# Transposing the attention's output on VectorE by 32x32 blocks instead of on TensorE

**Profile.** The page is one execution under the profiler, slowest core; times in us unless marked ns, Lnnn a source line. Parts: engine busy times, 40 slices in busy tenths (PEclk is TensorE's granted clock), DMA queues, the critical chain, the costliest instruction groups (busy, mean ns, idle before and its releaser), DMA issues.

```text
span 673.7 us, 13138 instructions
## 1 busy us (share of the span) xinstructions
PE 664.1 (99%) x5158; PEld 642.7 (95%) x5158; DVE 384.3 (57%) x546; ACT 243.1 (36%) x508; POOL 143.5 (21%) x135
## 2 busy tenths in 40 slices
PE   7999999999999999999999999999999999999997
PEld 6899999999999999999999999999999999999997
DVE  7868766414644732445572331312886866866865
ACT  3565433323333422323332221121453543543533
POOL 6631242401322231122242234061020000000000
PEclk9799999999999999999999999999999999999999
DMA  7595523105122210512211254130013203200102
GB/s 174 145 242 151 127 51 92 37 1 165 37 67 53 73 36 10 168 48 59 59 49 36 87 219 147 39 118 1 1 70 142 71 1 140 71 1 1 70 1 72
DMA packets 51789, 52.77 MB, mean 78 GB/s; under 512 B 4272, under 2 KB 46512, under 8 KB 51728
## 3 DMA queue, kind: packets, MB, share of 16 engines
q1 hardware_dynamic: 50816, 48.78, 24.0%
q0 software_dynamic: 912, 3.16, 1.6%
HBM read 37.76 MB, written 14.16 MB: 77 GB/s over the span
## 4 chain that ended last, share of the span: by engine, by line
PE 96%; DVE 1%; ACT 1%; DMA 0%; SPq 0%; issue 0%; POOL 0%; DVEq 0%; POOLq 0%
PE bank L518 82%; PE bank L538 4%; PE bank L568 3%; PE bank L557 2%; PE bank L575 2%; PE bank L547 2%; PE bank L616 1%; DMA f_raw<-in_f_t 0%; SPq L289 0%; DVE conv_acc L1251 0%; DVE w_tok_l L1060 0%; ACT w_tok_h L803 0%; POOL k_raw L461 0%; DVE inv_p L1014 0%; DVE p_sb L1007 0%
## 5 line engine op out<-in xcount | busy, mean ns | idle before, releaser
L1137 DVE SCALAR_TENSOR_TENSOR h_l<-bank,h_h 128x384 fp32r<-128x384 f32 x96 | 52.4, 550 | 167.2 <-ACT h_h L885 167.2
L885 ACT ACTIVATE h_h<-bank 128x384 fp32r<-128x384 f32 x96 | 47.2, 491 | 190.8 <-PE bank L518 190.8
L518 PE MATMUL bank<-h_h,w_ch_h 128*128 128x384 f32 x288 | 100.4, 349 | 0.0
L518 PE MATMUL bank<-h_h,w_ch_l 128*128 128x384 f32 x288 | 96.6, 335 | 0.0
L518 PE MATMUL bank<-u_h,w_ch_l 128*128 128x384 f32 x288 | 96.4, 335 | 0.0
L518 PE MATMUL bank<-u_l,w_ch_h 128*128 128x384 f32 x288 | 96.3, 334 | 0.0
L518 PE MATMUL bank<-u_h,w_ch_h 128*128 128x384 f32 x288 | 96.3, 334 | 0.0
L457 POOL TENSOR_TENSOR q_sc<-q_raw,p_sb 128x512 f32<-128x512 f32 x24 | 30.9, 1287 | 174.0 <-DVE p_sb L1007 171.5
L518 PE MATMUL bank<-h_l,w_ch_h 128*128 128x384 f32 x288 | 65.5, 335 | 0.0
L1251 DVE SCALAR_TENSOR_TENSOR conv_acc<-h_sb,conv_sb,conv_acc 128x768 f32<-128x768 f32 x62 | 63.8, 1029 | 2.2
L518 PE MATMUL bank<-w_out_h,g_h 128*128 128x384 f32 x192 | 64.3, 335 | 0.1
(11 more groups left out here) (121 smaller groups left out, 1202.9 us busy)
## 6 DMA issues: line engine op xcount, KB each, us to landing
f_raw<-in_f_t SPq DMA_DIRECT2D x48, 96.0 KB, 2.7
q_raw<-in_q_t SPq DMA_DIRECT2D x48, 96.0 KB, 2.6
k_raw<-in_k_t SPq DMA_DIRECT2D x48, 96.0 KB, 2.6
v_nat<-in_v_rows SPq DMA_DIRECT2D x24, 192.0 KB, 2.7
stage<-in_moe_w_ch SPq DMA_DIRECT2D x6, 768.0 KB, 5.3
z_scratch_h<-stage SPq DMA_DIRECT2D x24, 192.0 KB, 1.9
z_scratch_l<-z_out SPq DMA_DIRECT2D x24, 192.0 KB, 1.9
z_h<-z_scratch_h SPq DMA_DIRECT2D x4, 1152.0 KB, 5.4
```

The source lines that it names most:

```text
L518: mm = pe.matmul(dst, stationary(a), moving(c), start=start and n == 0, stop=stop and n == len(parts_) - 1, **kw)
L885: act.activation(h2_hl[0][n % 2][:, :], mix[3 + n % 2][:, 0:HALF], ACT.Relu).then_inc(h2_hi, 1)
L1137: dve.scalar_tensor_tensor(h2_hl[1][n % 2][:, :], mix[3 + n % 2][:, 0:HALF], 0.0, h2_hl[0][n % 2][:, :].bitcast(F32), ALU.max, ALU.subtrac ...
```

**Starting point.**

| what | value |
|---|---|
| median of the runs | 673.65 us |
| span of the profiled execution | 673.7 us |
| PE (TensorE matmul) busy | 664.1 us, 99% |
| PEld (weight load) busy | 642.7 us, 95% |
| DVE (VectorE) busy | 384.3 us, 57% |
| ACT (ScalarE) busy | 243.1 us, 36% |
| POOL (GpSimd) busy | 143.5 us, 21% |
| chain that ended last, by engine | PE 96%, DVE 1%, ACT 1% |
| transposing matmuls of x (line 616) | 72, 270 to 273 ns each |

**Computes.**

```python
f = sigmoid(f_logit)
for t in range(S):                              # attention
    state = f[:, :, t, :, None] * state + einsum('bhd,bhe->bhde', k[:, :, t], v[:, :, t])
    y[:, :, t] = einsum('bhd,bhde->bhe', q[:, :, t], state)
x = y.transpose(0, 2, 1, 3).reshape(B, S, H * D)
xt = x.transpose(0, 2, 1)
h = maximum(xt @ w_tok1, 0) @ w_tok2            # token mixing
u = x + h.transpose(0, 2, 1)
z = u + maximum(u @ w_ch1, 0) @ w_ch2           # channel mixing
h = maximum(z @ w_in, 0)                        # gated MLP
out = (h * sigmoid(conv(h, conv_w))) @ w_out    # conv: 3 taps along the sequence
```

**Modification.** For batches 1 to 3 the attention output is turned by VectorE: 32 instructions a batch, each transposing the 32x32 blocks of 32 partitions x 288 elements into a tile `x_turned`. They are placed in slots 13 (4), 14 (8), 16 (4), 21 (4), 22 (8) and 23 (4) of the batch before. TensorE leaves its transposes out and starts the bank with the first product. VectorE adds the bank to `x_turned` in place, ScalarE rounds that sum, and VectorE subtracts as before. Batch 0 stays as it was. Some tiles are moved in SBUF to make room, the recurrence (taken only when the flag says so) turns its output too, and loads that waited for `u_ps` at the end now wait for `u_lo`.

```diff
+        for n, half, i in ((13, 0, 0), (14, 0, 1), (14, 0, 2), (16, 0, 3), (21, 1, 0), (22, 1, 1), (22, 1, 2), (23, 1, 3)):
+            SLOTS[n].append(("turn_x", (half, i)))
         VERDICT = (("judge_p", 0), ("judge_y", 0), ("count", 0), ("flag", 0))
         for n, stage_ in zip((NIT - 4, NIT - 3, NIT - 2, NIT - 1), VERDICT):
             SLOTS[n].append(stage_)
...
     TensorE, tokens(b)
                     if i == 5:
-                        wait(pe, u_lo, NU * b + 1)
-                    for c in range(HCH):
+                        if is_first(b):
+                            wait(pe, u_lo, 1)
+                        else:
+                            wait(pe, u_sum, NU * (b - 1) + 1)
+                    for c in range(HCH if is_first(b) else 0):
                         pe.matmul(dst[:, c * P:(c + 1) * P], x_full[:, half * HCH + c, d * P:(d + 1) * P],
                                   ident[:, :], start=c == 0, stop=False, is_transpose=True, skip_group_check=True)
...
-                                         False, parts is LOWS_STATIONARY and j == TK - 1, parts, skip_group_check=True)
+                                         not is_first(b) and parts is TOPS_STATIONARY and j == 0,
+                                         parts is LOWS_STATIONARY and j == TK - 1, parts, skip_group_check=True)
...
     TensorE, channels1(b, n)
-                if n in (0, 1):
-                    wait(pe, u_lo, NU * b + 4 + n)
+                if n in (0, 1) and is_first(b):
+                    wait(pe, u_lo, 4 + n)
+                elif n in (0, 1):
+                    wait(pe, u_sum, NU * (b - 1) + 4 + n)
...
     ScalarE, mixed(b)
-                    wait(act, u_ps, NU * b + i + 1)
-                    act.activation(u_hl[0][:, d, half * HALF:(half + 1) * HALF],
-                                   mix[TOK2_BANK[i]][:, 0:HALF], ACT.Copy).then_inc(u_hi, 1)
+                    if is_first(b):
+                        wait(act, u_ps, i + 1)
+                        src = mix[TOK2_BANK[i]][:, 0:HALF]
+                    else:
+                        wait(act, u_sum, NU * (b - 1) + i + 1)
+                        src = x_turned[half][:, d, :]
+                    act.activation(u_hl[0][:, d, half * HALF:(half + 1) * HALF], src, ACT.Copy).then_inc(u_hi, 1)
...
     VectorE, slot(b, what, c)
+                if what == "turn_x":
+                    half, i = c
+                    wait(dve, x_kept, NCH * b + (half + 1) * HCH)
+                    turn(b, half, i, turned)
...
+            def turn(b, half, i, signal):
+
+                for q in range(P // 32):
+                    src = x_full[32 * i:32 * (i + 1), half * HCH:(half + 1) * HCH, :].rearrange(
+                        "p c (k d) -> p c k d", k=KD)[:, :, :, 32 * q:32 * (q + 1)]
+                    to = x_turned[half][32 * q:32 * (q + 1), :, :].rearrange(
+                        "p k (c s) -> p c k s", c=HCH)[:, :, :, 32 * i:32 * (i + 1)]
+                    dve.transpose(to, src).then_inc(signal, 1)
...
     VectorE, mixed(b, nxt)
-                for i in range(NU):
-                    half, d = divmod(i, KD)
+                if not is_first(b):
+                    wait(dve, turned, NTURN * b)
+                for i in range(NU + 1):
+                    if i < NU and not is_first(b):
+                        half, d = divmod(i, KD)
+                        wait(dve, u_ps, NU * b + i + 1)
+                        dve.tensor_tensor(x_turned[half][:, d, :], mix[TOK2_BANK[i]][:, 0:HALF], x_turned[half][:, d, :],
+                                          ALU.add).then_inc(u_sum, 1)
+                    if i == 0:
+                        continue
+                    half, d = divmod(i - 1, KD)
                     at = slice(half * HALF, (half + 1) * HALF)
-                    wait(dve, u_hi, NU * b + i + 1)
-                    dve.tensor_tensor(u_hl[1][:, d, at], mix[TOK2_BANK[i]][:, 0:HALF],
-                                      u_hl[0][:, d, at].bitcast(F32), ALU.subtract).then_inc(u_lo, 1)
+                    full = mix[TOK2_BANK[i - 1]][:, 0:HALF] if is_first(b) else x_turned[half][:, d, :]
+                    wait(dve, u_hi, NU * b + i)
+                    dve.tensor_tensor(u_hl[1][:, d, at], full, u_hl[0][:, d, at].bitcast(F32),
+                                      ALU.subtract).then_inc(u_lo, 1)
```

More of the change, by code:

```diff
@@ L100, in build @@
         state = sb("state", [P, NPR, D], F32, early)
+        p_ends = sb("p_ends", [P, NCH, NPR], F32, early)
+        y_sum = sb("y_sum", [P, NCH], F32, early)
+        verdict = sb("verdict", [P, NCH + 2], F32, early)
+        r_kv = sb("r_kv", [P, NPR, D], F32, early)
         sb("unused_h1", [P, (h1_end - nc.sbuf_base) // 4], F32, early)
@@ L112, in build @@
         decay = sb("decay", [P, NPR * P + 1], F32, early)
-        p_ends = sb("p_ends", [P, NCH, NPR], F32, early)
-        y_sum = sb("y_sum", [P, NCH], F32, early)
         state_blocks = sb("state_blocks", [P, NPR, 2 * D], F32, early)
-        verdict = sb("verdict", [P, NCH + 2], F32, early)
         fast_ok = sb("fast_ok", [1, 1], I32, early)
@@ L121, in build @@
         redone = sb("redone", [P, 1], F32, early)
+        x_turned = [stage[1][:, 0:KD * HALF].rearrange("p (k s) -> p k s", k=KD),
+                    sb("x_turned1", [P, KD, HALF], F32, early)]
         chunked = ExitStack()
@@ L132, in build @@
         r_y = sb("r_y", [P, NPR, TG], F32, recur)
-        r_kv = sb("r_kv", [P, NPR, D], F32, recur)
         r_state = sb("r_state", [P, NPR, D], F32, recur)
@@ L188, in build @@
         h1_ps, h1_hi, h1_lo = sem("h1_ps"), sem("h1_hi"), sem("h1_lo")
+        turned, u_sum = sem("turned"), sem("u_sum")
         u_ps, u_hi, u_lo = sem("u_ps"), sem("u_hi"), sem("u_lo")
@@ L248, in build @@
                 SLOTS[3 * c + 6].append(("blocks", c))
+        for n, half, i in ((13, 0, 0), (14, 0, 1), (14, 0, 2), (16, 0, 3), (21, 1, 0), (22, 1, 1), (22, 1, 2), (23, 1, 3)):
+            SLOTS[n].append(("turn_x", (half, i)))
+        assert NCH == 6 and NIT == 24
         VERDICT = (("judge_p", 0), ("judge_y", 0), ("count", 0), ("flag", 0))
@@ L252, in build @@
         WEIGHT_SLOTS = {1: 2, 2: 3, 4: 4, 7: 5}
+        NTURN = 2 * (P // 32) ** 2
         def is_first(b):
@@ L404, in y_store @@
                     sp.dma_start(out[b, s * P:(s + 1) * P, :], y_out[s][:, :]).then_inc(y_kept[s], 16)
-            sp.wait_ge(u_ps, NU * B)
+            sp.wait_ge(u_lo, NU * B)
             z_load(0)
@@ L497, in _ @@
             pool.wait_ge(odd_lo, NEVEN)
+            pool.wait_ge(u_lo, NU * B)
             load(EARLY_PIECES)
-            pool.wait_ge(u_ps, NU * B)
             for i in range(2):
@@ L522, in slot @@
             def slot(b, what, c):
-                g = NCH * b + c
+                g = NCH * b + c if isinstance(c, int) else None
                 if what == "scores":
@@ L1090, in recurrence @@
                                       ALU.subtract).then_inc(r_dve, 1)
+                if not is_first(b):
+                    dve.wait_ge(r_act, NG + NCH)
+                    wait(dve, turned, NTURN * b)
+                    for half in range(2):
+                        for i in range(P // 32):
+                            turn(b, half, i, r_step)
+                    dve.wait_ge(r_step, 5 * TG * NG + NTURN)
                 if is_first(b):
@@ L1126, in mixed @@
                     rest_of_weights(2)
-                for i in range(NU):
-                    half, d = divmod(i, KD)
-                    at = slice(half * HALF, (half + 1) * HALF)
-                    wait(dve, u_hi, NU * b + i + 1)
-                    dve.tensor_tensor(u_hl[1][:, d, at], mix[TOK2_BANK[i]][:, 0:HALF],
-                                      u_hl[0][:, d, at].bitcast(F32), ALU.subtract).then_inc(u_lo, 1)
-                    if i == 1 and is_first(b):
+                if not is_first(b):
+                    wait(dve, turned, NTURN * b)
+                for i in range(NU + 1):
[7 more added lines that the diff above has]
+                    half, d = divmod(i - 1, KD)
+                    at = slice(half * HALF, (half + 1) * HALF)
+                    full = mix[TOK2_BANK[i - 1]][:, 0:HALF] if is_first(b) else x_turned[half][:, d, :]
+                    wait(dve, u_hi, NU * b + i)
+                    dve.tensor_tensor(u_hl[1][:, d, at], full, u_hl[0][:, d, at].bitcast(F32),
+                                      ALU.subtract).then_inc(u_lo, 1)
+                    if i == 2 and is_first(b):
                         rest_of_weights(3)
```

**After the run.** Change in run time: +1.1%.

The changed kernel takes 681.6 us (median of four runs, 680.35 to 685.53) against 673.6 us before (672.53 to 675.18): ratio 1.0107, 95% interval 1.0071 to 1.0143. It is 1.1% slower, outside the range that was given.

The account below looks back on a forecast made before the run. The prediction took TensorE to bound the kernel, busy 664.1 of 673.7 us. It summed 673.65 - 5.1 (transposing matmuls gone) + 4.35 (later mark) = 672.9 us, and predicted 673.0 us, range 671.0 to 678.0.

Parts of the forecast that it names:

- The gain, 5.1 us in 15 groups without their transposing matmuls: Second token product, batches 1 to 3: five of six groups each give back about 0.34 us, 5.1 us in all.
- VectorE keeps up with the added addition: Addition beside the subtraction, two times 0.46 us, fits inside a group of six products (1.04 us), so VectorE just keeps up.
- A block transpose takes 0.35 to 0.37 us: VectorE's 32 x 288 block transposes: 0.35 to 0.37 us each, estimated from 0.46 us for 384 elements.
- The eight transposes of slot 22 just fit: Slot 22, VectorE ahead of the last low part: the eight transposes just fit where VectorE idles.
- The chain by flag and mark has no slack: Slot 23: four transposes ahead of flag and mark delay TensorE's next batch about 1.45 us, 4.35 us in three batches.
- A wait costs its length: TensorE's start of batches 1 to 3: the mark's delay of about 1.45 us entered the sum as 4.35 us.
- The strongest way to the other side: Slot 22: at 0.5 us a transpose, eight last 4 us, mark some 3.1 us late per batch, about 678 us; slower: chance 0.25.

**Why the prediction was wrong.**

**The main cause of the measured outcome**: VectorE makes its last transposes ahead of the mark that lets TensorE start the next batch. The mark comes about 2.8 us later in each of three batches, and TensorE waits 8.1 us for it in all. It then makes some of the next products at half its clock, which costs about another 3.4 us. Against that stand the 4.9 us that the change really gains. With four of the 32 transposes of a batch moved behind the mark, and nothing else changed, the kernel took 670.83 us instead of 681.6.

- *The gain, 5.1 us in 15 groups without their transposing matmuls: right.* With VectorE's transposes left out the lowest run was 4.9 us under the lowest before (667.66 against 672.52), and the groups follow each other at 1.04 instead of 1.40 us.
- *VectorE keeps up with the added addition: right.* In batches 1 to 3 TensorE never waited for the addition or the subtraction beside it, neither with the transposes left out nor with them spread over idle time.
- *A block transpose takes 0.35 to 0.37 us: wrong, and the first step that failed.* It was scaled from additions of 384 elements that stand 0.46 us apart (two of them last 1.02 us, one 0.56). The transposes stand 0.50 us apart. Not the price per element was missed, which by the lengths of transposes of 96 and 288 elements is 1.05 ns against the additions' 1.2, but the overlap: such an addition starts some 0.08 us before the one ahead of it ends, while each transpose writes to other 32 partitions than the one ahead of it and starts 0.03 us after its end. Transposes of 96 elements did overlap where they wrote to the same 32 partitions (0.16 to 0.20 us apart, 0.22 to 0.27 us long).
- *The eight transposes of slot 22 just fit: wrong, and it followed from that.* They last 3.97 us where 2.9 us were idle. `h_l`, the last low part, starts 1.04 us later than before, and with it the flag and the mark are late. The slack was used up to the last tenth by an estimate that could be off by a third, in a place with 12 transposes nearly in a row.
- *The chain by flag and mark has no slack: right.* TensorE waited for the mark as soon as it moved, 8.1 us in place of the 4.35 predicted. Copies with part of the transposes moved agree: with four of slot 22's eight moved behind the mark the wait was 5.4 us, with slot 23's four moved 1.7.
- *A wait costs its length: wrong. The sum put the low clock behind it at nothing.* Behind the three waits 8, 18 and 10 products stood 0.32 us apart in place of 0.17 in the profiled execution. With 11 idle matmuls of TensorE in the wait, and VectorE's work unchanged, the products ran at the full rate and the lowest run was 4.4 us over the lowest before, in place of 7.8. With the transposes left out and the delay made by memsets, slow products followed all three waits, so they belong to the wait.
- *The strongest way to the other side, a transpose at 0.5 us, the mark 3.1 us late and 678 us: the right mechanism and the right 0.5 us.* It had 9.3 us of waits where 8.1 were measured, and still ended 3.6 us under 681.6, mostly for want of the low clock.

With lowest runs: 672.5 - 4.9 + 8.1 + 3.4 = 679.1; the lowest was 680.35. The trace has places for the other 1.2 us. The 8.1 us count from the modelled ends of matmuls; by the distances between their starts the three waits took 2.63, 3.02 and 2.99 us, 0.5 us more in all. The product that restarts TensorE takes 0.1 us more than its neighbours even at full rate, 0.3 us in all. And the small product that judges y stands behind four transposes of slot 21: there TensorE's products lie 0.65, 0.60 and 0.59 us apart instead of 0.39, another 0.7 us. No run tested these three by themselves.

**What to carry to other kernels.**

Work moved to an engine that is only 57% busy is free only where that engine idles; look at what the same engine must signal next, and put the moved work behind the signal if nothing needs it sooner. Here the transposes were first needed some 8 us after the mark, and the same 32 instructions made the kernel 1.1% slower in one order and 0.7% faster in the other. For an instruction that no row times, give the sum twice, with the estimate and with half as much again, and ask whether it will overlap with its neighbours as the rows do that it is scaled from. Where the engine waiting is TensorE, add its low clock to a new wait as a term that may come: here 8 to 18 products at 0.15 us more each behind most waits of 1.9 us and longer, and none behind waits of 0.7 us.

**What the runs showed of the hardware.**

- VectorE's 32x32 block transposes in float32, 32 partitions x 288 elements, last 0.47 us and start 0.50 us apart when each writes to other 32 partitions than the one before; of 32 x 96 the first to new partitions lasts 0.27 us and starts 0.25 us behind the start of the one before, the next ones in the same partitions follow at 0.20 and 0.16 us. The Trainium skill, page "VectorE: DVE Perf Modes", section "The three transpose paths", gives 311 ns for 128x128 in bf16 and says that only 32x32 blocks are turned; no run here has that shape. By the two lengths measured here one of 128 elements would last about 0.27 + 32 x 0.00105 = 0.30 us, an estimate.
- TensorE's clock after a wait is not settled by the wait's length: waits of 2.5 to 2.9 us were followed by 8, 18 and 10 slow products in one run and by 8, 9 and none in another; waits of 1.6 and 1.9 us by none and none, another of 1.9 us by 10; waits up to 0.7 us by none. Waits of 3.2 to 3.7 us were each followed by 9 or 10, and in a single run waits of 3.5 to 3.6 us by 18, 15 and 10. The slow products can begin at once or up to seven products later.
- Idle matmuls in the wait hold the clock at 1.00, but 22 of them (a float32 128x128 one took 0.22 us) ran 1.9 to 2.3 us past the mark and cost more than they saved; 11 took 2.4 us.
